# Column softmax weights turned by VectorE and transfers, and the routing moved to earlier steps

## The edit

VectorE now turns `a2T` in blocks of 32 by 32 into `a2_blocks` (which lies where `aT_lo` lies), and 16 transfers of SyncE put the blocks into `a2T` as rows, for the batches a = 1 to 7. The transposes of TensorE and the two copies of VectorE are gone for these batches; batch 0 keeps them. The clearing transfers of a layer are issued behind these moves. The routing of layers 1 to 7 goes to earlier steps: logits summed in step 4, ranks in 5, gates and rows in 6, and rows sent in 8, where they were in 5, 11, 12 and 13. ScalarE's 16 small copies (`move_sent`) go from step 12 to step 8, and some row softmax work goes one step later. In layer 8 the routing of the last batch lies at steps 4 to 10.

```diff
+        a2_blocks = [at(f"a2_blocks{n}", [P, 16, 2, NS], fp32, offset=aT_lo_at + 8 * S * n) for n in range(2)]
...
+        a2_rows = a2T[:, :, :].rearrange("p g s -> p (g s)").rearrange("p (t c n) -> p t c n", t=4, c=DC)
...
+            def move_a2(a):
+                sp.wait_ge(a2_blocks_ready, 2 * a)
+                for c in range(DC):
+                    blocks = a2_blocks[a % 2][NS * c:NS * c + NS].rearrange("p (t q) g n -> p t q (g n)", t=4)
+                    for q in range(DC):
+                        sp.dma_start(a2_rows[NS * q:NS * q + NS, :, c, :], blocks[:, :, q, :]).then_inc(a2_rows_in, 16)
...
                     load_XT(b + 2)
+                move_a2(b + 1)
+                if b + 2 < B:
+                    sp.wait_ge(v_ps, NV * b + NV)
+                    load_stT(b + 2)
                     clear_pair(b, 3 * b)
                     clear_pair(b, 3 * b + 1)
-                    sp.wait_ge(v_ps, NV * b + NV)
-                    load_stT(b + 2)
                     sp.wait_ge(sread_ps, b + 2)
...
             def read_states(a):
-                pe.wait_ge(a2_ready, 2 * a + 2)
+                if a == 0:
+                    pe.wait_ge(a2_ready, 2)
+                    weights = a_flat
+                else:
+                    pe.wait_ge(a2_rows_in, 16 * DC * DC * a)
+                    weights = a2T[:, :, :].rearrange("p g s -> p (g s)")
...
+                elif f == 5 and b < B:
+                    ranks(r, 4)
+                elif f == (4 if b < B else 5) and r is not None:
                     flip_parts(r)
...
-                elif f == (11 if b < B else 8) and r is not None:
-                    if b < B:
-                        pe.wait_ge(v_lo_done, v_count(b, 3, 0))
+                elif f == 8 and b == B:
                     ranks(r, 4)
                 elif f == 12 and a is not None:
                     pe.wait_ge(v_lo_done, v_count(b, 3, 1))
...
-                    flip_a2(a, 0, aux[0])
-                    flip_a2(a, 1, aux[1])
...
+            def turn_a2(a, g):
+                dve.wait_ge(a2T_ready, 2 * a + g + 1)
+                dve.transpose(a2_blocks[a % 2][:, :, g, :], a2T[:, g, :].rearrange("p (k n) -> p k n", n=NS)).then_inc(a2_blocks_ready, 1)
...
             def a_lo(a, g):
+                if a > 0 and g == 0:
+                    dve.wait_ge(a2_rows_in, 16 * DC * DC * a)
...
# VectorE, layer(b)
-                        elif f == 5:
+                        if f == (4 if b < B else 6):
                             add_logits(r)
-                        elif f == 6:
                             route(r, 4)
+                        elif f == (5 if b < B else 8):
+                            route_ranks(r, 4)
+                        if f == (6 if b < B else 8):
+                            sum_gates(r, 4)
+                            route_gate(r, 4)
+                            route_rows(r, 4)
...
                         elif f == 9:
+                            turn_a2(a, 0)
+                            turn_a2(a, 1)
                             norm_rows(a, 0)
...
+                    if r is not None and f == (8 if b < B else 10):
+                        send_rows(r)
                     if a is not None:
-                        if f == 12:
-                            keep_a2(a, 0, aux[0])
-                            keep_a2(a, 1, aux[1])
-                        elif f == 13:
+                        if f == 13:
```

More of the change, by code:

```diff
@@ L62, in build @@
         aT_hi = [at(f"aT_hi{n}", [P, 2, S], f32r) for n in range(2)]
+        aT_lo_at = cursor[0]
         aT_lo = [at(f"aT_lo{n}", [P, 2, S], f32r) for n in range(2)]
+        a2_blocks = [at(f"a2_blocks{n}", [P, 16, 2, NS], fp32, offset=aT_lo_at + 8 * S * n) for n in range(2)]
         win = at("win", [P, DC, FF1], fp32)
@@ L196, in build @@
         aT_hi_done, aT_lo_done, a2_ps, a2_ready = sem("aT_hi_done"), sem("aT_lo_done"), sem("a2_ps"), sem("a2_ready")
+        a2_blocks_ready, a2_rows_in = sem("a2_blocks_ready"), sem("a2_rows_in")
         sread_ps, read_kept, read_turned, sread_kept = sem("sread_ps"), sem("read_kept"), sem("read_turned"), sem("sread_kept")
@@ L574, in read_states @@
                             q = 2 * P * t + 2 * NS * c
-                            last = pe.matmul(aux[0][D * i:D * i + D, P * u:P * u + P], a_flat[:, q:q + 2 * NS], X[:, t, P * c:P * c + P],
+                            last = pe.matmul(aux[0][D * i:D * i + D, P * u:P * u + P], weights[:, q:q + 2 * NS], X[:, t, P * c:P * c + P],
                                              start=(t == 0), stop=(t == 3))
@@ L701, in beside_down @@
                 a, r = b + 1 if b < B - 1 else None, b - 1 if b > 0 else None
-                if f == 3 and r is not None:
-                    if b < B:
-                        pe.wait_ge(v_lo_done, v_count(b, 1, 1))
-                    else:
-                        pe.wait_ge(v_lo_done, v_count(B - 1, NV - 1, 1))
+                if f == 3 and r is not None and b < B:
+                    pe.wait_ge(v_lo_done, v_count(b, 1, 1))
+                    logit_parts(r)
+                elif f == 4 and b == B:
+                    pe.wait_ge(v_lo_done, v_count(B - 1, NV - 1, 1))
                     logit_parts(r)
@@ L709, in beside_down @@
                     read_states(0)
-                elif f == 4 and r is not None:
+                elif f == 5 and b < B:
+                    ranks(r, 4)
+                elif f == (4 if b < B else 5) and r is not None:
                     flip_parts(r)
@@ L714, in beside_down @@
                         pe.wait_ge(lg_copied, r + 1)
+                        pe.wait_ge(rank_read, r + 2)
                     else:
@@ L913, in keep_parts, with move_sent @@
                     act.copy(parts[:, P * g:P * g + P], aux[g][:, 0:P]).then_inc(parts_kept, 1)
-            def move_sent(r):
+            def move_sent(r, tiles):
                 act.wait_ge(sent_ready, r + 1)
-                for t in range(4):
+                for t in tiles:
                     for k in range(4):
                         last = act.copy(sent_by_tile[NS * k:NS * k + NS, t, :], sent_by_block[NS * t:NS * t + NS, k, :])
-                last.then_inc(sent_moved, 1)
+                last.then_inc(sent_moved, len(tiles))
             def exp_gates(r, tiles):
@@ L929, in beside_g @@
                 a, r = b + 1 if b < B - 1 else None, b - 1 if b > 0 else None
-                if r is not None and f == 4:
+                if r is not None and f == (4 if b < B else 5):
                     keep_parts(r)
-                elif a is not None and f in (9, 10):
-                    exp_rows(a, f - 9)
+                elif a is not None and f in (9, 11):
+                    exp_rows(a, f // 2 - 4)
+                elif r is not None and b < B and f == 8:
+                    move_sent(r, (0,))
+                elif b == B and f in (9, 10):
+                    move_sent(r, (2 * f - 18,))
             def g_step(b, f):
@@ L994, in layer @@
                     if r is not None:
-                        if f == 7:
+                        if f == (5 if b < B else 7):
                             exp_gates(r, 4)
@@ L1008, in layer @@
                             keep_v(a, 0)
-                    if r is not None and f == (12 if b < B else 9):
-                        move_sent(r)
+                    if r is not None and b < B and f == 8:
+                        move_sent(r, (1, 2, 3))
+                    elif b == B and f in (9, 10):
+                        move_sent(r, (2 * f - 17,))
                     if b == B - 1 and f == 8:
@@ L1139, in max_rows @@
                 dve.wait_ge(sc_turned, 2 * (a - 1) + p + 1)
-                step = Steps(dve, att_step, att_base(a) + 6 + p, 1)
+                step = Steps(dve, att_step, att_base(a) + 6 + 4 * p, 1)
                 s3 = a_buf[:, p, :].rearrange("p (h n) -> p h n", n=NS)
@@ L1148, in norm_rows @@
                 a3 = a_buf[:, p, :].rearrange("p (h n) -> p h n", n=NS)
-                step = Steps(dve, att_step, att_base(a) + (8 if a else 4) + 3 * p, 3)
+                step = Steps(dve, att_step, att_base(a) + (7 + 4 * p if a else 4 + 3 * p), 3)
                 step(dve.reduce_sum(sum1[p], a3, AX.X))
@@ L1187, in beside_g @@
                     norm_T(a, 0)
-                elif f == 9:
+                elif f == 10:
                     max_rows(a, 1)
-                elif f == 10:
-                    turn_rows(a, 0)
-                elif f == 11:
+                elif f == 12:
                     turn_rows(a, 1)
@@ L1261, in sum_gates @@
                 T = tiles
-                step = Steps(dve, route_step, RS * r + 6, 1)
+                step = Steps(dve, route_step, RS * r + 6 + T, 1)
                 dve.wait_ge(edif_ready, r + 1)
@@ L1269, in route_gate @@
                 T = tiles
-                step = Steps(dve, route_step, RS * r + 7, 4)
+                step = Steps(dve, route_step, RS * r + 7 + T, 4)
```

(35 more changed lines are left out.)

## What the kernel has to compute

```python
scores = scale * np.matmul(x, state.transpose(0, 1, 3, 2))      # a: softmax over the states
xread = np.matmul(a, state)
scores2 = scale * np.matmul(state, x.transpose(0, 1, 3, 2))     # a2: softmax over the tokens
a2 = np.exp(scores2 - scores2.max(-1, keepdims=True))
a2 /= a2.sum(-1, keepdims=True) + 1e-09
sread = np.matmul(a2, x)
...
x = leaky(concat(xread, sread) @ w_in) @ w_out                  # 4608 rows of 512
...
logits = x @ w_gate; e_idx = np.argmax(logits, axis=1)
out[mask] = gate_w[mask, None] * eom[mask, e, None] * (np.maximum(x[mask] @ w1[e], 0.0) @ w2[e])
```

## Where the time went without the edit

| what | value |
|---|---|
| median of 3 runs | 1112.65 us (1112.12 to 1113.06) |
| the profiled execution's own time | 1111.99 us |
| its span in the profile | 1110.3 us |
| TensorE (PE) busy | 1086.8 us, 98% of the span |
| VectorE (DVE) busy | 640.3 us, 58% |
| ScalarE (ACT) busy | 406.6 us, 37% |
| PE busy in 472 to 544 us (layer 6) | 71.91 of 72.00 us |
| share of the DMA engines in 400 to 472 us, in 472 to 544 us | 0.72, 0.07 |
| PE in the chain that ended last | 89% |
| granted TensorE clock | 0.999 of full speed |

### Its profile

The page is one execution under the profiler, slowest core; times in us unless marked ns, Lnnn a source line. Parts: engine busy times, 40 slices in busy tenths (PEclk is TensorE's granted clock), DMA queues, the critical chain, the costliest instruction groups (busy, mean ns, idle before and its releaser), DMA issues.

```text
span 1110.3 us, 18680 instructions
## 1 busy us (share of the span) xinstructions
PE 1086.8 (98%) x6754; PEld 884.4 (80%) x6755; DVE 640.3 (58%) x1431; ACT 406.6 (37%) x856; POOL 201.3 (18%) x298
## 2 busy tenths in 40 slices
PE   6999999999999999999999999999999999999997
PEld 3777777777777777777777889889988989888896
DVE  7685675765855765856655577654333336376342
ACT  4444343433443533433433555241211124244121
POOL 1000011020020020110200304522222233333331
PEclk9999999999999999999999999999999999999999
DMA  9498396594791992910132201556121123644110
GB/s 342 146 301 232 97 300 180 162 297 119 228 298 52 294 284 71 289 65 1 40 76 69 65 1 55 139 158 186 38 57 47 47 58 75 181 97 137 40 52 27
DMA packets 75123, 150.03 MB, mean 135 GB/s; under 512 B 13343, under 2 KB 14623, under 8 KB 75040
## 3 DMA queue, kind: packets, MB, share of 16 engines
q1 hardware_dynamic: 61808, 115.47, 36.9%
q0 software_dynamic: 13248, 33.71, 10.1%
HBM read 131.24 MB, written 92.01 MB: 201 GB/s over the span
## 4 chain that ended last, share of the span: by engine, by line
PE 89%; DVE 5%; DMA 3%; ACT 2%; issue 1%; SPq 0%; DVEq 0%; POOL 0%; ACTq 0%; POOLq 0%
PE bank L524 28%; PE bank L526 27%; PE bank L525 27%; PE bank L557 3%; PE bank L575 1%; DMA raw<-w_dram 1%; PE bank L602 1%; DVE w_lo L1377 1%; DMA win<-w_in_dram 1%; DMA y_buf<-w_out_dram 1%; PE bank L535 1%; PE bank L564 1%; DVE gT_lo L1211 1%; DVE g_buf L1201 1%; PE bank L793 0%
## 5 line engine op out<-in xcount | busy, mean ns | idle before, releaser
L524 PE MATMUL bank<-wout_lo,gT_hi 128*128 128x512 f32 x544 | 213.6, 393 | 0.2 <-DVE gT_lo L1211 0.2
L526 PE MATMUL bank<-wout_hi,gT_hi 128*128 128x512 f32 x544 | 212.1, 390 | 0.0
L525 PE MATMUL bank<-wout_hi,gT_lo 128*128 128x512 f32 x544 | 211.8, 389 | 0.0
L1201 DVE TENSOR_TENSOR g_buf<-g_buf,bank 128x512 f32<-128x512 f32 (+1 forms) x144 | 93.8, 651 | 96.3 <-ACT g_buf L941 96.1
L524 PE MATMUL bank<-xgT_lo,w_hi 128*128 128x256 f32 x512 | 144.6, 282 | 1.1 <-DVE hT_lo L1520 0.6
L526 PE MATMUL bank<-xgT_hi,w_hi 128*128 128x256 f32 x512 | 143.8, 281 | 0.0
L525 PE MATMUL bank<-xgT_hi,w_lo 128*128 128x256 f32 x512 | 143.8, 281 | 0.0
L949 ACT CAST gT_hi<-g_buf 128x512 fp32r<-128x512 f32 (+1 forms) x144 | 86.0, 597 | 157.5 <-DVE g_buf L1201 157.4
L417 POOL DMA_INDIRECT rows_dram<-y_buf,row_i x34 | 34.8, 1025 | 541.5 <-DVE row_i L1324 521.2
L1211 DVE TENSOR_TENSOR gT_lo<-g_buf,gT_hi 128x512 fp32r<-128x512 f32 (+1 forms) x144 | 95.1, 661 | 65.0 <-ACT gT_hi L949 63.4
L1039 ACT ACTIVATE hT_hi<-bank 128x256 fp32r<-128x256 f32 x128 | 49.1, 383 | 220.5 <-PE bank L526 220.4
(11 more groups left out here) (225 smaller groups left out, 1725.0 us busy)
## 6 DMA issues: line engine op xcount, KB each, us to landing
rows_dram<-x_in_dram SPq DMA_DIRECT2D x17, 4128.0 KB, 26.9
xq<-rows_dram POOLq DMA_DIRECT2D x88, 128.0 KB, 2.8
raw<-w_dram SPq DMA_DIRECT2D x20, 512.0 KB, 8.7
raw<-w_dram SPq DMA_DIRECT2D x10, 1024.0 KB, 11.3
X<-x_in_dram SPq DMA_DIRECT2D x8, 1024.0 KB, 12.6
XT<-xT_in_dram SPq DMA_DIRECT2D x7, 1024.0 KB, 5.7
win<-w_in_dram SPq DMA_DIRECT2D x4, 1024.0 KB, 13.2
y_buf<-w_out_dram POOLq DMA_DIRECT2D x6, 512.0 KB, 6.8
```

Source lines behind the costliest of these rows:

```text
L524: pe.matmul(o, l_hi, r_lo, start=first, stop=False)
L525: pe.matmul(o, l_lo, r_hi, start=False, stop=False)
L526: return pe.matmul(o, l_hi, r_hi, start=False, stop=last)
L1201: dve.tensor_tensor(g_buf[:, n, 0:w], g_buf[:, n, 0:w], up_b[n][:, 0:w], ALU.max).then_inc(g_ready, 1)
```

## Expected

TensorE, busy for 98% of the span, was taken to set the time. From 1112.65 us, 6.2 us for seven transpose bursts was subtracted, with nothing added for VectorE, routing or transfers: 1106.4 us, range 1104.6 to 1111.0.

## On the chip

New time over old: 1.0017, so close to no change.

The kernel after takes 1114.80 us (median of 19 runs, 1113.17 to 1117.04), the kernel before 1112.77 us (19 runs): a ratio of 1.0017, 95% interval 1.0011 to 1.0023. The change costs 2.0 us where 6.2 us were to be won.

The account below looks back on a forecast made before the run.

Parts of the forecast that it names:

- the whole gain that was forecast: TensorE in seven layers: removing eight transposes of column weights saves about 0.88 us per burst, 6.2 us in all.
- the list of what comes: SyncE's queue: sixteen new 32 KB transfers between normalised weights and their use, 10.5 us in all, fitting with 3.6 to spare.
- the queue should be empty then: SyncE's queue when the new transfers are issued: empty, as the clears of the row buffer come behind them; no size given.
- even with the two copies: VectorE: two copies traded for two block transposes of the same size, about even.
- TensorE's lead of one step: Routing moved to earlier steps: none seen that it fills beyond this lead; no time counted.
- the 7.5 of the estimate: SyncE issuing the 16 transfers: 0.47 us each where the queue is idle, 7.5 us in all.
- a window: From turned blocks ready at 526 us to TensorE's use at 541.0 less 0.88: 14 us for the transfers.
- The strongest rival: SyncE issues at 1.81 us each, 29 us for 16; TensorE waits 18 us in seven layers; near 1232 us; no own chance.
- the moved routing: Routing work only moved to earlier steps, with no term for it in the sum.

## Looking back

### Why the prediction was wrong

**The main cause: one load that stood behind transfers which the change issues later.** In the kernel after, SyncE issues the clears of the row buffer after 16 new transfers; behind them come a token load and, once in the run, the gate columns for the logits. These were issued from 97.66 us instead of 81.90, TensorE stood idle for 5.34 us ahead of the first logits product, and its granted clock was at 0.50 after it, up to 116 us, and back at 1.00 from 118 us. With the loads of the gate columns put ahead of the clears, and nothing else changed, the kernel took 1108.9 us instead of 1114.8: set against the kernel before in each comparison this is 6.2 us, as much as the whole gain that was forecast. The step that failed is the list of what comes: the prediction counted the 16 new transfers alone. Putting the clears behind them was taken only as a gain ("the queue should be empty then"), and what is issued behind the clears was put at nothing, where it cost those 6.2 us. For the new transfers the step was right. The later issuing order alone, in the kernel before, did not bring that wait: its gate columns were issued from 89.50 us, and it took 1115.2 us instead of 1113.1 by other waits, which were only read from its rows. In the kernel after, 10.4 us of issuing the 16 transfers stand ahead of the clears as well.

The trace of before had a sign of it. Behind the clears of layer 0, the load of one batch's states took 11.23 us to issue (start us, us, SyncE's queue):

```profile
52.72 9.40 SPq L304 DMA_DIRECT2D rows_dram<-x_in_dram  x2
65.81 11.23 SPq L295 DMA_DIRECT2D stT<-stT_in_dram  x1
```

In the kernel after, where that load stands ahead of the clears, it took 0.59 us.

The Trainium skill, "DMA: Bandwidth & Descriptors", section "Queues, rings and completion order", says that on each DMA engine descriptors are consumed in ring order. The trace fits it: the 32 KB loads landed in a median of 8.1 us behind the clears, and in 2.2 us ahead of them; that the order within the rings did it, and not the bandwidth shared with the clears, no run here shows. "TensorE: Matmul & The Clock Gate", Part 1, of the Trainium skill says that a gate sets TensorE's clock by how busy the engine has been; here the trace agrees, with 0.50 after the idle time and 1.00 from 118 us on.

**The second cause: VectorE's order in step 10.** The prediction took VectorE's two block turns to be even with the two copies that they replace, being of the same size, and saw no routing that would fill more than TensorE's lead of one step. The split of the value weights, an operand of the up-projection of step 12, had no such lead: in layer 6 of the kernel before it ended 0.15 us ahead of the product that needs it. In the kernel after, the two block turns (1.30 us) come ahead of that split, with a turn of the row weights (0.6 us) right before it; the copies had come behind it. TensorE waited up to 0.7 us for the split in each of layers 1 to 6, 4.0 us in all. With the split put ahead of the row turn, the kernel took 1105.1 us instead of 1108.9; in layer 6 the product still started 0.52 us behind the one ahead of it then, where others have 0.23. "The same size" was right as a sum of work; the block turns had moved from behind a deadline to ahead of it. What share of the delay is theirs, and what that of the routing and softmax work that changed its step, was not separated.

**What was right.** The transposes cost what the prediction said: eight of them put back on the identity cost 5.7 us in seven layers, uncertain by about 2 us; 6.2 were forecast. The Trainium skill, "TensorE: Matmul & The Clock Gate", Part 4, gives about 275 ns for a 128 by 128 bf16 transpose within a kernel. The trace shows nearly the same duration for the fp32 ones here, a median of 272 ns; but eight in a row took 0.79 us from start to next start, and about seven times that distance is what their removal gave. The transfers were in time: 16 issues took 10.3 to 11.4 us, not the 7.5 of the estimate, within a window that was 14.9 us in layer 6 (14 were estimated), and the product that needs them never waited. The strongest rival, slow issuing at 1.81 us each and a time of 1232 us, did not happen: with little else in the queue one issue had a median of 0.60 us.

**What the sum left out on the good side.** With the gate columns ahead of the clears, the split ahead of the row turn, and the transposes put back, the kernel still was 2.3 us faster than the one before. The prediction put the moved routing at nothing. In the profiles the gain lies late: from the transposes of layer 6 to the end of the span it is 571.9 us, and 574.4 in the kernel before. Three waits of TensorE in the last two dense layers (1.2, 0.9 and 0.8 us) are absent there; this fits, but the moved routing was not run alone.

The parts add up to what was measured, as each is the step from one kernel to the next: -2.3 (the rest), -5.7 (the transposes), +3.8 (the split behind the turn), +6.2 (the late gate columns) = +2.0 us.

### What to carry to other kernels

When transfers are put into an engine's issuing order, or others are put behind them, go through everything that this engine issues afterwards, once-only loads above all, and set each against the moment at which its user asks. Where an engine has free time on average, look for the deadline inside the step: work that moves from behind an operand that the bottleneck waits for to ahead of it can cost up to its full length, even if the sum stays equal. A small change in the total can be two large terms that cancel; the list of waits of the bottleneck engine, before against after, shows where to look for them first.

### What the runs showed of the hardware

Issuing a transfer is not free of the traffic ahead of it: the token load of layer 0, a single transfer, was issued in 0.37 us before and in 16.50 us right behind two clears of 4128 KB, and SyncE issued nothing else in that time. An idle stretch of 5.34 us cost TensorE more than its length: its granted clock was 0.50 afterwards, and from the first logits product on the same run of products took 7.00 us instead of 5.47. The two together are near 6.9 us; bringing the loads forward gave 6.2 back, uncertain by more than 1 us (from the intervals).
